# The last stage of a recurrence, experts and gated-layer kernel: banks, resident weights and the order of splits

## Chip, cores and metric

The kernel runs on one core of a Trainium2 chip. The metric is the device time of one launch in microseconds (us).

## What is computed

Inputs are float32. Three layers follow each other; the change lies in the third alone.

```
x = recurrence(r, k, v, w, u)          # 4 x 8 heads, 768 steps, dim 48 -> 3072 tokens x 384
x = x + gate * relu(x @ w1[e]) @ w2[e] # top-1 of 8 experts, where x @ w_skip > 0
h = x @ w_in                           # 3072 x 384  @ 384 x 2048
g = h * clip(h + 3, 0, 6) / 6
out = g @ w_out                        # 3072 x 2048 @ 2048 x 384
```

## The kernel before

The last stage works on six groups of 512 tokens (columns of a matmul), features on partitions. The 2048 hidden features are 16 blocks of 128. Each float32 operand is split into a high part, rounded to the type that TensorE takes (a copy on ScalarE, ACT), and a low part (a subtraction on VectorE, DVE); a product is three matmuls: high by high, high by low, low by high.

**Group 0** (first 512 tokens) is computed block by block: `hidden(f)` is nine matmuls over the three 128-row pieces of the features, into one of two banks `FP[f % 2]` (banks 0 and 1), then `out_block(f - 2)` nine more into the sums `OP[0]` (banks 4, 5, 6). Between them stand, on ACT, `raised(f)` (relu(h + 3), line 1287) and `high_of(f)` (line 1293), and on DVE `bend(f)` (min with 6, times h, line 1035) and `rest_of(f)` (the low part of g, line 1041). `hidden(f)` waits until block f - 2 is bent. **Groups 1 to 4** are done in two wide passes (`WIDE = 2`) of eight steps: a step takes two blocks p and a square of 2 x 2 pieces of x, and gets the four hidden results c11, c21, c12, c22 with seven products (Strassen-Winograd: sums of weights S1 to S4, sums of x T1 to T4, partial results p1, u2, p7, u4 copied by ACT and added by DVE) besides the two times two of the third piece (K20, K21 by K2A, K2B); bank 0 (`XB`) and bank 1, and 7, 2, 3 in the first step, hold them. Between the products stand the output blocks of the step before (`previous(j)`), so that PE has work while DVE adds. **Group 5** (the tail) is computed as group 0, with two banks.

**Weights.** `load_block(n)` on SP fetches a block of w_in and w_out (384 KB; from block 16 on the 192 KB of w_out only) into `wm_raw[n % 3]`; a load waits until block n - 3 has been split (`wol_done`) and, in group 0, its sums built (`sr_done`). `split_first(f)` splits the w_in pieces into `wa_hi[p]`, `wa_lo[p]`, p = f // 2, which stay on chip for the wide passes and the tail: three pieces of even blocks, two of odd ones (A22, K21), and four sums per pair (`split_sums`, from `s_raw`, built by POOL in `weight_sums(p)`). The third piece of an odd block, A21, is not kept: in group 0 it is split with the block of w_out in `split_out(f)` (512 columns for odd f) and used from that ring of four; for the tail it is loaded once more (line 578) into `x_sq`, split at lines 1387 and 1137 and waited for by `hidden(1)` of the tail.

**x.** `load_squares` on SP (line 525) fetches a group of 512 tokens from DRAM in four loads of many 128-byte pieces, after which `squares(n)` transposes it on DVE (three instructions); `row_sums(w)` makes T1 to T4 on DVE, and `split_rows` splits nine pieces.

**The order** is written out by hand for every engine. Group 0 on DVE and ACT, per f: `split_first(f + 2)`, `split_out(f + 1)`, `raised`/`bend(f)`, `high_of`/`rest_of(f)`, for even f `split_sums`; `squares(0)` at f = 4, `squares(1)` at 8, `row_sums(0)` at 10, splits of rows from 11 on, the last three before the first wide step. In a wide step both `split_out` follow the first bend; `squares` come at p = 2 and 4, `row_sums(1)` at p = 5, nine row splits for the second pass at p = 7: four before c21, one before the low part of the second unit, four at the end. c12 is followed by its bend, then c22. SP, in order: loads 0 to 4 of the blocks, `load_squares` of group 1, loads 5 to 9, `load_squares` of group 2, loads 10 to 15. POOL: sums of the last expert tile for the scatter (line 712), two scatters (718), which the square loads wait for, then `weight_sums(0)` to `(7)`.

Of the kernel before, what the change touches and what calls it, by code (L numbers as in the profile page):

```python
# [113 lines left out]
def build(nc, wrkv, u_in, wg_in, w1_in, w2_in, wm_in, out, xa, xb, gate_by_token):  # L114
    ctx = ExitStack()
    with ctx:
# [20 lines left out]
        logits = sb("logits", [P, UNITS, GW])  # L137
        lparts = sb("lparts", [P, UNITS, 2, GW])
# [120 lines left out]
        wo_size = [DM if i % 2 == 0 else P + DM for i in range(RING)]  # L259
        wo_hi = [part(f"wo_hi{i}", n) for i, n in enumerate(wo_size)]  # L260
        wo_lo = [part(f"wo_lo{i}", n) for i, n in enumerate(wo_size)]
# [11 lines left out]
        rel = [plain(f"rel{i}", GT) for i in range(2)]  # L273
        o_sb = plain("o_sb", KD, GT)
        p1_sb, u2_sb = plain("p1_sb", GT), plain("u2_sb", GT)
        p7_sb, u4_sb = p1_sb, u2_sb
        s_raw = plain("s_raw", 4, P)
        for p in (3, 1, 2):
            weights(p)
        a21_hi, a21_lo = xs_hi[:, 3:5, :], xs_lo[:, 3:5, :]  # L280
        a21_raw = x_sq[:, 0:2 * GT].rearrange("p (a n) -> p a n", a=2)
        A12, K20, A11, A22, K21, S1, S2, S3, S4 = range(9)
# [3 lines left out]
        TP_FIRST = [psum[:, 3, :], psum[:, 1, :], psum[:, 2, :]]  # L286
        FP = [psum[:, i, :] for i in range(2)]
# [9 lines left out]
        def regular_weights(hi, lo, f, odd_hi, odd_lo):  # L297

            p = f // 2
            if f % 2 == 0:  # L300
                return [(hi[p][:, i, :], lo[p][:, i, :]) for i in (A11, A12, K20)]
            return [(odd_hi, odd_lo)] + [(hi[p][:, i, :], lo[p][:, i, :]) for i in (A22, K21)]

        def out_weights(n):

            i = n % RING
            return wo_hi[i][:, wo_size[i] - DM:], wo_lo[i][:, wo_size[i] - DM:]
# [115 lines left out]
        a21_in = sem("a21_in")  # L423
        a21h_done = sem("a21h_done")
        a21l_done = sem("a21l_done")
# [47 lines left out]
        def _(sp):  # L473
# [104 lines left out]
            sp.dma_start(a21_raw.rearrange("p a (b c) -> p (a b) c", c=P),  # L578
                         wm_in.rearrange("p (a o) n -> p o a n", o=2)[:, 1, :, 2 * P:KD * P]).then_inc(a21_in, 16)
# [12 lines left out]
        def _(pool):  # L592
# [162 lines left out]

            pool.wait_ge(dlo_done, SB)
# [3 lines left out]
            for p in range(TWOS):  # L760
                weight_sums(p)

        @block.vector
        def _(dve):
# [219 lines left out]
            def squares(n):  # L984

                dve.wait_ge(xin_s, 16 + 16 * (P // SQ) * (n + 1))
                for k in range(KD):
                    nc.vector.transpose(x_T[:, 2 * k + n % 2, :], x_sq[:, k * GT:(k + 1) * GT]).then_inc(xt_done, 1)

            def row_sums(w):  # L990

                ready(dve, xt_done, KD * (2 * w + 2) - 1)
                b11, b12, b21, b22 = (x_T[:, i, :] for i in range(4))
                nc.vector.tensor_tensor(t_raw[0], b12, b11, ALU.subtract).then_inc(t_done, 1)
                dve.wait_ge(t_done, 4 * w + 1)
                nc.vector.tensor_tensor(t_raw[1], b22, t_raw[0], ALU.subtract).then_inc(t_done, 1)
                nc.vector.tensor_tensor(b12, b22, b12, ALU.subtract).then_inc(t_done, 1)
                dve.wait_ge(t_done, 4 * w + 3)
                nc.vector.tensor_tensor(t_raw[2], b21, t_raw[1], ALU.subtract).then_inc(t_done, 1)
# [10 lines left out]
            def split_first(f):  # L1010
                ready(dve, wmh_done, f)
                at = slice(0, 3) if f % 2 == 0 else slice(3, 5)
                n = (at.stop - at.start) * P
# [9 lines left out]
            def split_out(n):  # L1023
                ready(dve, woh_done, n)
                if n < K2:
                    at, raw = slice(0, wo_size[n % RING]), wm_raw[n % RAW][:, WF - wo_size[n % RING]:]
                else:
                    at, raw = slice(wo_size[n % RING] - DM, wo_size[n % RING]), wm_raw[n % RAW][:, 0:DM]
                nc.vector.tensor_tensor(wo_lo[n % RING][:, at], raw, wo_hi[n % RING][:, at].bitcast(F32),  # L1029
                                        ALU.subtract).then_inc(wol_done, 1)  # L1030
# [42 lines left out]

            for w in range(WIDE):
                for p in range(TWOS):
# [3 lines left out]
                    late = q > 0  # L1079
                    if late:  # L1080
                        bend(unit - 1, c[3])
# [724 lines left out]
```

## Time and profile before

| | us |
|---|---|
| median of 3 runs | 725.32 |
| lowest, highest | 724.58, 725.88 |
| the profiled execution's own time | 726.58 |
| its span, first to last instruction | 724.8 |

The profile is one execution. PE is TensorE's matmuls, PEld its weight loads, POOL is GpSimd, SPq the queue of SyncE. Times are us from the start of the span; "xN" is a number of instructions; a bracket behind an instruction gives how long its engine was idle before it and who released it.

### The profile page before, as it was taken

What the parts mean: (1) busy time and instruction counts of PE and PEld (TensorE: products, weight loads), DVE (VectorE), ACT (ScalarE), POOL (GpSimd) and SP (SyncE); (2) the same over time, 40 slices, a digit from 0 to 9 for tenths busy, and PEclk for the clock granted to TensorE, in tenths of its full rate; (3) what the DMA queues carried; (4) which work ended last, traced back from release to release, by engine and by line L of the source; (5) the groups of instructions that cost most, each with busy time, mean ns of one, the idle gap of its engine ahead of it and who ended that gap; (6) DMA issues with size and microseconds to landing.
All of it is one profiled execution on the core that took longest, in us unless ns stands there. A gap on an engine that the chain in (4) does not pass through costs nothing.

```text
span 724.8 us, 14222 instructions
## 1 busy us (share of the span) xinstructions
PE 688.5 (95%) x4957; PEld 585.0 (81%) x4957; DVE 508.2 (70%) x759; ACT 355.3 (49%) x673; POOL 168.8 (23%) x218
## 2 busy tenths in 40 slices
PE   5989898999999999989989899999999999999998
PEld 4778787779999999977768688878788888877886
DVE  6999999975877776777786566675766656565443
ACT  2324243421655566645566555455664555564443
POOL 8644444313645444433220000000000000000000
PEclk9999999999999999999999999999999999999999
DMA  8988887163665566637720233100017000023111
GB/s 336 359 312 294 286 302 261 68 238 113 229 220 209 212 223 234 222 125 128 131 77 23 82 72 55 33 23 23 22 66 131 22 23 23 22 62 121 54 45 44
DMA packets 63711, 100.11 MB, mean 138 GB/s; under 512 B 35570, under 2 KB 49582, under 8 KB 58420
## 3 DMA queue, kind: packets, MB, share of 16 engines
q1 hardware_dynamic: 53616, 83.99, 36.2%
q10 hardware_dynamic: 7236, 9.67, 3.7%
q0 software_dynamic: 2816, 5.88, 2.6%
q8 instruction: 26, 0.43, 0.3%
q14 instruction: 17, 0.14, 0.1%
HBM read 83.03 MB, written 17.32 MB: 138 GB/s over the span
## 4 chain that ended last, share of the span: by engine, by line
PE 66%; DVE 16%; issue 7%; DMA 3%; ACT 3%; POOL 2%; SPq 1%; ACTq 1%; DVEq 0%; POOLq 0%; PEldq 0%
PE psum L1574 15%; PE psum L1576 15%; PE psum L1575 15%; PE psum L1668 14%; PE psum L1479 3%; DVE attention L778 2%; DMA wm_raw<-wm_in_dram 2%; DVE attention L797 2%; DVE attention L814 1%; ACT g_hi L1293 1%; DVE attention L805 1%; DMA attention<-wrkv_dram 1%; DVE c_sb L1035 1%; DVE g_lo L1041 1%; DVE xs_lo L1004 1%
## 5 line engine op out<-in xcount | busy, mean ns | idle before, releaser
L1574 PE MATMUL psum<-g_hi,wo_hi 128*128 128x512 f32 x288 | 112.9, 392 | 0.0
L1576 PE MATMUL psum<-g_hi,wo_lo 128*128 128x512 f32 x288 | 112.8, 392 | 0.0
L1575 PE MATMUL psum<-g_lo,wo_hi 128*128 128x512 f32 x288 | 112.8, 392 | 0.0
L1041 DVE TENSOR_TENSOR g_lo<-c_sb,g_hi 128x512 fp32r<-128x512 f32 x96 | 66.5, 693 | 50.9 <-ACT g_hi L1293 50.1
L1293 ACT CAST g_hi<-c_sb 128x512 fp32r<-128x512 f32 x96 | 59.7, 621 | 69.1 <-DVE c_sb L1035 43.6
L1287 ACT ACTIVATE rel<-c_sb,three 128x512 f32<-128x512 f32 x64 | 46.3, 723 | 69.5 <-DVE c_sb L1110 34.6
L1668 PE MATMUL psum<-xs_hi,wa_hi 128*128 128x512 f32 x176 | 69.9, 397 | 4.9 <-DVE c_sb L1124 2.0
L1035 DVE SCALAR_TENSOR_TENSOR c_sb<-rel,c_sb 128x512 f32<-128x512 f32 x64 | 44.3, 693 | 38.0 <-ACT rel L1287 37.9
L1668 PE MATMUL psum<-xs_lo,wa_hi 128*128 128x512 f32 x176 | 68.6, 390 | 0.0
L1668 PE MATMUL psum<-xs_hi,wa_lo 128*128 128x512 f32 x176 | 68.6, 390 | 0.0
L1574 PEld LDWEIGHTS psum<-g_hi,wo_hi 128*128 128x128 f32 x288 | 54.5, 189 | 11.5
L1576 PEld LDWEIGHTS psum<-g_hi,wo_lo 128*128 128x128 f32 x288 | 54.4, 189 | 11.6
L1575 PEld LDWEIGHTS psum<-g_lo,wo_hi 128*128 128x128 f32 x288 | 54.5, 189 | 11.5
L1574 PE MATMUL psum<-xg_hi,w_hi 128*128 128x240 f32 x192 | 52.8, 275 | 0.4 <-DVE xg_lo L929 0.4
L1576 PE MATMUL psum<-xg_hi,w_lo 128*128 128x240 f32 x192 | 52.7, 275 | 0.0
L1575 PE MATMUL psum<-xg_lo,w_hi 128*128 128x240 f32 x192 | 52.7, 275 | 0.0
L1029 DVE TENSOR_TENSOR wo_lo<-wm_raw,wo_hi 128x384 fp32r<-128x384 f32 x64 | 36.7, 593 | 17.3 <-ACT wo_hi L1282 17.3
L1668 PEld LDWEIGHTS psum<-xs_hi,wa_hi 128*128 128x128 f32 x176 | 33.2, 188 | 15.7 <-DVE c_sb L1124 3.5
L619 POOL TENSOR_TENSOR attention<-attention 128x256 f32<-128x256 f32 x46 | 37.0, 808 | 33.5 <-PE psum L1438 19.5
L1574 PE MATMUL psum<-w_hi,h_hi 128*128 128x384 f32 x128 | 43.5, 340 | 0.0
L1575 PE MATMUL psum<-w_lo,h_hi 128*128 128x384 f32 x128 | 42.9, 335 | 0.0
L1576 PE MATMUL psum<-w_hi,h_lo 128*128 128x384 f32 x128 | 42.9, 335 | 0.0
(206 smaller groups left out, 1524.9 us busy)
## 6 DMA issues: line engine op xcount, KB each, us to landing
experts<-w_in_dram SPq DMA_DIRECT2D x17, 1536.0 KB, 7.2
attention<-wrkv_dram SPq DMA_DIRECT2D x24, 1024.0 KB, 5.1
wm_raw<-wm_in_dram SPq DMA_DIRECT2D x48, 192.0 KB, 2.4
attention<-wrkv_dram SPq DMA_DIRECT2D x24, 260.0 KB, 2.8
wm_raw<-wm_in_dram SPq DMA_DIRECT2D x16, 384.0 KB, 3.5
xa_dram<-attention ACTq DMA_DIRECT2D x24, 192.0 KB, 2.4
xb_dram<-attention ACTq DMA_DIRECT2D x24, 192.0 KB, 2.6
x_in<-xb_dram SPq DMA_DIRECT2D x20, 192.0 KB, 5.4
```

What stands on the lines that cost most here:

```text
L619: ins = nc.gpsimd.tensor_tensor(rk[s][:, 2 * i:2 * i + 2, :], r_raw[s][:, 2 * i:2 * i + 2, :], k_raw[s][:, 2 * i:2 * i + 2, :], ALU.mult)
L778: nc.vector.tensor_tensor_scan(flat(rest[c % 3])[:, ::-1], w_raw[s][:, 1:PAIRS * Q + 1][:, ::-1], flat(last1)[:, ::-1], 0.0, ALU.mult, ALU ...
L1029: nc.vector.tensor_tensor(wo_lo[n % RING][:, at], raw, wo_hi[n % RING][:, at].bitcast(F32), ALU.subtract).then_inc(wol_done, 1)
L1035: nc.vector.scalar_tensor_tensor(out=c_sb[:, u % 4, :], in0=rel[u % 2][:], scalar=6.0, in1=x, op0=ALU.min, op1=ALU.mult).then_inc(g6_done, 1)
L1041: nc.vector.tensor_tensor(g_lo[:, u % 3, :], c_sb[:, u % 4, :], g_hi[:, u % 3, :].bitcast(F32), ALU.subtract).then_inc(glo_done, 1)
L1287: nc.scalar.activation(rel[u % 2][:], x, ACT.Relu, bias=three[:, 0:1]).then_inc(rel_done, 1)
L1293: nc.scalar.copy(g_hi[:, u % 3, :], c_sb[:, u % 4, :]).then_inc(ghi_done, 1)
L1479: ins = pe.matmul(YP[outs, x, j * P:(j + 1) * P], v_sb[s][:, h * HP2:(h + 1) * HP2], att[q][:, h, :], start=(c == 0), stop=(j == 1), skip_ ...
L1574: pe.matmul(dst, a_hi, b_hi, start=first, stop=False)
L1575: pe.matmul(dst, a_hi, b_lo, start=False, stop=False)
L1576: return pe.matmul(dst, a_lo, b_hi, start=False, stop=last)
L1668: ins = pe.matmul(dst, b[p][:, a, :], y[:, x, :], start=first and i == 0, stop=i == 2, skip_group_check=True)
```

## The change

- Group 0 uses three banks for `hidden` (1, 3, 2 in turn), and `hidden(f)` waits for the bend of block f - 3. The first transposes go to banks 3, 0, 2. The first wide step no longer waits for a bend before A11·B11 (bank 0 is free) and not for c11 before S3·T3.
- `wa_hi`, `wa_lo` hold ten pieces: A21 stays on chip. `split_first` always takes 384 columns, `split_out` always 384. The tail's load and splits of A21 are gone. Room for it comes from shared memory: `rel[1]` lies on `iota_p`, `p1_sb` on `delta`, `s_raw` on the routing table.
- Group 0, per f: `raised`/`bend(f)`, `split_out(f)`, `high_of`/`rest_of(f)`, `split_first(f + 2)`, `split_sums`. `split_first(0)` and `(1)` stand before the splits of x, `(2)` behind them.
- Transposes, row sums and row splits are issued one or two per step. T1, T4, B22, K2B are split in the first step of a pass (T1, T4 before the copy of p1 when w = 0, behind the copy of p7 when w = 1; B22, K2B behind the first low part).
- In a wide step `split_out` of the first block follows the second bend, that of the second block the third; c22 is added right behind c12; in the first step the second unit's rest is behind both adds and ACT copies u4 before it raises the second unit.
- The tail: `split_out(f)` behind `rest_of(f)`.
- POOL: `weight_sums(0)` stands before the sums for the scatter.

```diff
         for p in (0, 7, 6, 5, 4):
-            wa_hi[p], wa_lo[p] = part(f"wa_hi{p}", 9, P), part(f"wa_lo{p}", 9, P)
+            wa_hi[p], wa_lo[p] = part(f"wa_hi{p}", 10, P), part(f"wa_lo{p}", 10, P)
...
-        TP_FIRST = [psum[:, 3, :], psum[:, 1, :], psum[:, 2, :]]
-        FP = [psum[:, i, :] for i in range(2)]
+        TP_FIRST = [psum[:, i, :] for i in (3, 0, 2)]
+        FP = [psum[:, i, :] for i in (1, 3, 2)]
+        FP_TAIL = [psum[:, i, :] for i in range(2)]
...
+        def hidden_weights(f):
+            forms = (A21, A22, K21) if f % 2 else (A11, A12, K20)
+            return [(wa_hi[f // 2][:, i, :], wa_lo[f // 2][:, i, :]) for i in forms]
+        def block_out(f):
+            return FP[f % 3] if f < K2 else FP_TAIL[f % 2]
...
-            ready(sp, xt_done, KD * (2 * WIDE + 1) - 1)
-            sp.dma_start(a21_raw..., wm_in...).then_inc(a21_in, 16)
...
+            weight_sums(0)
             pool.wait_ge(dlo_done, SB)
             sums(last)
             pool.wait_ge(xin_s, 16)
             scatter(last)
-            for p in range(TWOS):
+            for p in range(1, TWOS):
                 weight_sums(p)
...
             split_first(0)
+            split_first(1)
             for k in range(KD):
                 low(6 + k, TP_FIRST[k], xs_hi[:, 6 + k, :], k)
-            split_first(1)
+            split_first(2)
             split_out(0)
             for f in range(K2):
-                if f + 2 < K2:
-                    split_first(f + 2)
-                if f + 1 < K2:
-                    split_out(f + 1)
-                bend(f, FP[f % 2])
-                rest_of(f)
+                bend(f, block_out(f))
+                if f:
+                    split_out(f)
+                rest_of(f)
+                if f and f + 2 < K2:
+                    split_first(f + 2)
                 if f % 2 == 0:
                     split_sums(f // 2)
-                if f == 4:
-                    squares(0)
-                if f == 8:
-                    squares(1)
-                if f == 10:
-                    row_sums(0)
-                if f in (11, 12, 13):
-                    i = 2 * (f - 11)
-                    split_rows(0, (i, i), (i + 1, i + 1))
-            split_rows(0, (6, T4), (7, B22), (8, K2B))
+                if f in (4, 8):
+                    squares(f // 8, (0,))
+                if f in (5, 9):
+                    squares(f // 8, (1, 2))
+                if f in (10, 12):
+                    row_sum(0, 0 if f == 10 else 3)
+                if f == 11:
+                    row_sum(0, 1)
+                    row_sum(0, 2)
+                if f == 13:
+                    split_rows(0, (0, B11), (1, B21))
+                if f == 14:
+                    split_rows(0, (2, K2A))
+                if f == 15:
+                    split_rows(0, (3, T2), (4, T3))
...
+                    else:
+                        split_rows(0, (5, T1), (6, T4))
                     dve.wait_ge(p1_done, q + 1)
-                    nc.vector.tensor_tensor(c[0], y1, p1_sb[:], ALU.add).then_inc(c11_done, 1)
+                    nc.vector.tensor_tensor(c[0], y1, p1_sb, ALU.add).then_inc(c11_done, 1)
                     bend(unit, c[0])
-                    if late:
+                    if q:
                         rest_of(unit - 1)
-                    for i in range(2):
-                        split_out(wide_block(w, p, i))
                     if p == 0:
+                        if w:
+                            split_rows(w, (5, T1), (6, T4))
                         ready(dve, yf_done, K2 - 1 if w == 0 else unit - 3)
                         flush(max(2 * w - 1, 0))
...
                     rest_of(unit)
+                    if p == 0:
+                        split_rows(w, (7, B22), (8, K2B))
...
-                    if p == 5 and w < WIDE - 1:
-                        row_sums(w + 1)
-                    if p == TWOS - 1:
-                        if w < WIDE - 1:
-                            split_rows(w + 1, (0, B11), (1, B21), (2, T2), (3, T3))
+                    if p in (5, 6) and w < WIDE - 1:
+                        for i in (0, 1) if p == 5 else (2, 3):
+                            row_sum(w + 1, i)
+                    if final:
+                        split_rows(w + 1, (0, B11), (1, B21))
...
                     nc.vector.tensor_tensor(c[1], y2, u2_sb[:], ALU.add).then_inc(c21_done, 1)
-                    bend(unit + 1, c[1])
-                    rest_of(unit + 1)
+                    def rest_of_second():
+                        bend(unit + 1, c[1])
+                        if final:
+                            split_rows(w + 1, (2, K2A))
+                        if ending:
+                            low(2, x_T[:, 4, :], xs_hi[:, 2, :], KD + 9 * WIDE + 2)
+                        split_out(wide_block(w, p, 0))
+                        rest_of(unit + 1)
+                    if q:
+                        rest_of_second()
                     nc.vector.tensor_tensor(c[2], y3, u4_sb[:], ALU.add).then_inc(c12_done, 1)
-                    bend(unit + 2, c[2])
                     nc.vector.tensor_tensor(c[3], XB, p7_sb, ALU.add).then_inc(c22_done, 1)
+                    if q == 0:
+                        rest_of_second()
+                    if final:
+                        split_rows(w + 1, (3, T2), (4, T3))
+                    bend(unit + 2, c[2])
+                    split_out(wide_block(w, p, 1))
                     rest_of(unit + 2)
...
                 rest_of(u)
+                split_out(TAIL_BLOCK + f)
...
-                free(pe, g6_done, u, 2)
+                free(pe, g6_done, u, 2 if tail else 3)
...
                     if q:
                         pe.wait_ge(c22_done, q)
-                    else:
-                        ready(pe, g6_done, K2 - 2)
                     product(XB, w, p, A11, B11, True).then_inc(c11p_done, 1)
                     previous(0)
                     pe.wait_ge(p1_done, q + 1)
                     product(XB, w, p, S2, T2, False).then_inc(u2p_done, 1)
-                    pe.wait_ge(c11_done, q + 1)
+                    if q:
+                        pe.wait_ge(c11_done, q + 1)
                     product(y2, w, p, S3, T3, True).then_inc(p7p_done, 1)
```

ACT's order changes in step with DVE's.

## Rows read from the trace of the kernel before

**Rows 1.** The page's first part, TensorE: busy us, share of the span, instructions.

```profile
PE 688.5 (95%) x4957; PEld 585.0 (81%) x4957; DVE 508.2 (70%) x759; ACT 355.3 (49%) x673; POOL 168.8 (23%) x218
```

**Rows 2.** Timeline of PE, 319 to 655 us: start, length, instruction, [idle before, releaser].

```profile
319.11 0.40 PE L1576 MATMUL psum<-xs_hi,wa_lo 128*128 128x512 f32 x1
321.35 0.47 PE L1574 MATMUL psum<-xs_hi,wo_hi 128*128 128x512 f32 x1 [1.84 <-DVE wo_lo L1029]
...
330.42 0.47 PE L1574 MATMUL psum<-xs_hi,wo_hi 128*128 128x512 f32 x1 [1.07 <-DVE wo_lo L1029]
...
339.17 0.47 PE L1574 MATMUL psum<-xs_hi,wo_hi 128*128 128x512 f32 x1 [0.34 <-DVE wo_lo L1029]
...
376.40 0.47 PE L1574 MATMUL psum<-xs_hi,wo_hi 128*128 128x512 f32 x1 [2.70 <-DVE wo_lo L1029]
...
390.38 0.39 PE L1668 MATMUL psum<-xs_hi,wa_hi 128*128 128x512 f32 x1
...
406.57 0.50 PE L1668 MATMUL psum<-xs_hi,wa_hi 128*128 128x512 f32 x1 [1.97 <-DVE c_sb L1124]
...
410.93 0.51 PE L1668 MATMUL psum<-xs_hi,wa_hi 128*128 128x512 f32 x1
...
482.41 0.50 PE L1668 MATMUL psum<-xs_hi,wa_hi 128*128 128x512 f32 x1 [0.67 <-DVE c_sb L1110]
...
514.51 0.50 PE L1668 MATMUL psum<-xs_hi,wa_hi 128*128 128x512 f32 x1 [0.42 <-DVE c_sb L1110]
...
525.06 0.50 PE L1668 MATMUL psum<-xs_hi,wa_hi 128*128 128x512 f32 x1 [0.73 <-DVE c_sb L1083]
...
646.62 0.50 PE L1574 MATMUL psum<-xs_hi,wa_hi 128*128 128x512 f32 x1 [0.69 <-DVE c_sb L1124]
...
654.09 0.47 PE L1574 MATMUL psum<-xs_hi 128*128 128x512 f32 x1 [1.03 <-DVE xs_lo L1137]
```

**Rows 3.** One stretch after 321.35: window, its us, PE busy, granted clock, DMA share, GB/s.

```profile
322.40:325.80 3.40, 3.40 (x10) 0.50 0.77 226
```

**Rows 4.** Groups of instructions: busy us, mean ns, idle before; and the transposes at 431.64.

```profile
L1041 DVE TENSOR_TENSOR g_lo<-c_sb,g_hi 128x512 fp32r<-128x512 f32 x96 | 66.5, 693 | 50.9 <-ACT g_hi L1293 50.1
L1293 ACT CAST g_hi<-c_sb 128x512 fp32r<-128x512 f32 x96 | 59.7, 621 | 69.1 <-DVE c_sb L1035 43.6
L1029 DVE TENSOR_TENSOR wo_lo<-wm_raw,wo_hi 128x384 fp32r<-128x384 f32 x64 | 36.7, 593 | 17.3 <-ACT wo_hi L1282 17.3
...
431.64 1.89 DVE L988 STREAM_TRANSPOSE x_T<-x_in 128x512 f32<-128x512 f32 x3
```

**Rows 5.** Timeline of SP's queue and POOL, 310 to 322 us.

```profile
310.67 1.29 SPq L498 DMA_DIRECT2D wm_raw<-wm_in_dram  x3
...
315.03 1.89 POOL L712 TENSOR_TENSOR experts<-delta,experts 128x384 f32<-128x384 f32 x2 [10.47 <-DVE d_lo L982]
...
318.39 0.99 POOL L718 DMA_INDIRECT xb_dram<-experts,to_col  x1 [0.30 <-issue]
319.38 0.54 POOL L749 TENSOR_TENSOR s_raw<-wm_raw 128x128 f32<-128x128 f32 x1
...
320.73 0.79 POOL L752 TENSOR_TENSOR s_raw<-s_raw,wm_raw 128x128 f32<-128x128 f32 x1
321.59 0.46 POOL L754 TENSOR_TENSOR s_raw<-wm_raw,s_raw 128x128 f32<-128x128 f32 x1
```

**Rows 6.** SP's queue around the square loads (L525), and from the chain, load 10's landing.

```profile
323.14 5.90 SPq L525 DMA_DIRECT2D x_in<-xb_dram  x4
...
344.52 0.33 SPq L498 DMA_DIRECT2D wm_raw<-wm_in_dram  x1
344.90 4.79 SPq L525 DMA_DIRECT2D x_in<-xb_dram  x4
...
349.79 5.07 DMA wm_raw<-wm_in_dram
```

**Rows 7.** ACT's flush in the first wide step.

```profile
398.06 1.09 ACT L1299 ACTIVATE o_sb<-psum 128x512 f32<-128x512 f32 x2 [0.63 <-PE psum L1576]
```

More of the change, by code:

```diff
@@ L1309, in _ @@
                 high(6 + k, TP_FIRST[k])
-            split_first(1)
+            split_first(2)
             split_out(0)
             for f in range(K2):
-                if f + 2 < K2:
-                    split_first(f + 2)
-                if f + 1 < K2:
-                    split_out(f + 1)
-                ready(act, fp_done, f)
-                raised(f, FP[f % 2])
-                high_of(f)
+                ready(act, fp_done, f)
+                raised(f, block_out(f))
+                if f:
+                    split_out(f)
+                high_of(f)
+                if f and f + 2 < K2:
+                    split_first(f + 2)
                 if f % 2 == 0:
                     split_sums(f // 2)
-                if f in (11, 12, 13):
-                    split_rows(0, *((B11, B21), (K2A, T2), (T3, T1))[f - 11])
-            split_rows(0, T4, B22, K2B)
+                if f >= 13:
+                    split_rows(0, *((B11, B21), (K2A,), (T2, T3))[f - 13])
             for w in range(WIDE):
@@ L1330, in _ @@
                     unit = wide_unit(w, p, 0)
+                    final = p == TWOS - 1 and w < WIDE - 1
+                    ending = p == TWOS - 1 and w == WIDE - 1
+                    if q == 0:
+                        split_rows(0, T1, T4)
                     if p == 1 and w:
@@ L1336, in _ @@
                         act.wait_ge(c22_done, q)
[L1337 removed]
+                    nc.scalar.copy(p1_sb, XB).then_inc(p1_done, 1)
                     act.wait_ge(c11_done, q + 1)
@@ L1346, in _ @@
                     act.wait_ge(p7p_done, q + 1)
-                    nc.scalar.copy(p7_sb[:], y2).then_inc(p7_done, 1)
-                    for i in range(2):
-                        split_out(wide_block(w, p, i))
+                    nc.scalar.copy(p7_sb, y2).then_inc(p7_done, 1)
                     if p == 0:
+                        if w:
+                            split_rows(w, T1, T4)
                         ready(act, yf_done, K2 - 1 if w == 0 else unit - 3)
@@ L1353, in _ @@
                     high_of(unit)
-                    if p == TWOS - 1:
-                        if w < WIDE - 1:
-                            split_rows(w + 1, B11, B21, T2, T3)
-                        else:
-                            for k in range(2):
-                                ready(act, xt_done, KD * (2 * WIDE + 1) - 1)
-                                high(k, x_T[:, 2 * k, :])
+                    if p == 0:
+                        split_rows(w, B22, K2B)
+                    if final:
+                        split_rows(w + 1, B11, B21)
+                    if ending:
+                        ready(act, xt_done, KD * (2 * WIDE + 1) - 1)
+                        for k in range(2):
+                            high(k, x_T[:, 2 * k, :])
+                    if p == TWOS - 1:
                         act.wait_ge(c21p_done, q + 1)
-                        if w < WIDE - 1:
-                            split_rows(w + 1, K2A)
-                        else:
-                            high(2, x_T[:, 4, :])
+                    if final:
+                        split_rows(w + 1, K2A)
+                    if ending:
+                        high(2, x_T[:, 4, :])
                     act.wait_ge(c21_done, q + 1)
+                    if q == 0:
+                        act.wait_ge(u4p_done, q + 1)
+                        nc.scalar.copy(u4_sb[:], XB).then_inc(u4_done, 1)
                     raised(unit + 1, c[1])
-                    act.wait_ge(u4p_done, q + 1)
-                    nc.scalar.copy(u4_sb[:], XB).then_inc(u4_done, 1)
+                    if q:
+                        act.wait_ge(u4p_done, q + 1)
+                        nc.scalar.copy(u4_sb[:], XB).then_inc(u4_done, 1)
+                    split_out(wide_block(w, p, 0))
                     high_of(unit + 1)
@@ L1375, in _ @@
                     raised(unit + 3, c[3])
-                    if p == TWOS - 1 and w < WIDE - 1:
-                        split_rows(w + 1, T1, T4, B22, K2B)
-            split_out(TAIL_BLOCK)
             for f in range(K2):
@@ L1662, in product @@
             def product(dst, w, p, a, x, first):
-                order = (B11, B21, T2, T3, K2A, T1, T4, B22, K2B) if w else range(9)
+                order = (B11, B21, K2A, T2, T3, T1, T4, B22, K2B)
                 if p == 0:
-                    ready(pe, xlo_done, KD + 9 * w + list(order).index(x))
+                    ready(pe, xlo_done, KD + 9 * w + order.index(x))
                 for i, (b, y) in enumerate(((wa_hi, xs_hi), (wa_hi, xs_lo), (wa_lo, xs_hi))):
```

129 lines of the change are left out of this document (42 added, 87 removed).

## Prediction

> **What bounds the kernel now.** The profile's first part comes first [rows 1]: TensorE (PE) is busy 95% of the span, so only PE's idle time and slow matmuls can be won. The change touches nothing before 314 us, so the timeline of PE from there to the end is next. Matmuls of 512 columns start every 0.227 us when nothing is late (nine of them, one block or three products, take 2.04 us). Wherever two starts lie further apart, that is loss, and the releaser in brackets says who was late [rows 2]. The idle figure in the bracket is short of the loss: from 319.11 to 321.35 is 2.24 us, 2.01 more than a pitch, for an idle of 1.84, and the next matmul starts 0.07 late, so I count idle + 0.25.
>
> Three clusters. (1) The 16 hidden blocks of the first 512 tokens: the odd ones wait for the low half of their A21 weights (line 1029): hidden(1) 2.1, (3) 1.3, (5) 0.6, (9) 0.9, (13) 2.9, and hidden(7) and (11) 0.3 each without a named releaser: 8.4 us. (2) The first wide step: 4.9 us, since from its opening (390.38) to S2·T2 of the next step (410.93) 20.55 us pass and 69 matmuls need 15.64. (3) Single waits later: 0.9 (482.41), 0.7 (514.51), 0.5 and 1.0 (a pair that ends at 525.06), 0.9 (646.62), 1.3 (654.09). After three of the stalls (idle 1.84, 2.70, 1.97) the granted clock is 0.50 (1.2 GHz) for a stretch [rows 3]; matmuls there start 0.2 us further apart, and each stretch costs 1.5 us (the third lies inside cluster 2). After idle times of 1.07 and less it stayed at 2.4 GHz. In all about 22 us are lost. (Of hidden(7), (9), (11) and the first of the pair no row is shown; they repeat the pattern.)
>
> **Part 1, first 512 tokens.** Per block PE needs 4.08 us (hidden and output). DVE issues bend, low half of g, of the first-layer block, of the output block, and every second time of the sums. By the durations [rows 4] that is 0.69 + 0.69 + 0.59 + 0.59 + 0.69/2 = 2.9 us (bend and the low half of the sums as long as that of g), ACT less: neither is the bound; the stalls come from order. Before, ACT and DVE hold bend(f) behind the splits of blocks f+1 and f+2, and hidden(f+1) waits for one of them. After, bend(f) is first in the step, A21 is split with its neighbours as one 384-column piece two steps ahead, and three banks let PE run to hidden(f+2).
> Start: PE ends hidden(0) at 319.3. Block 1's first-layer split now lies before the x splits (three loads issued from 310.67 [rows 5], block 1 landed by about 315.3 at the landings of rows 6; ACT 0.5 and DVE 0.6 fit before the second x split, so no delay; bound 0 to 0.5). hidden(1), hidden(2), output(0) follow without a gap to 325.46. Block 3 reuses block 0's buffer. Its load waited for the sums, done at 322.05 [rows 5]; now for the output split of block 0 (DVE about 319.6), so it lands near 323 and its low half is there near 325.2. hidden(3) at 325.5 instead of 330.42: lead 5.0 (2.1 + 1.5 clock + 1.3).
> Then the queue of SP. Load 4 waits for the output split of block 1, now inside step 1: by the chain raise, bend, high, low, sums, raise, bend, split from 319.5 it ends near 324.0 (before, load 4 went right behind load 3). Behind it stand the four transposed-square loads and load 5. The second set of squares shows the same sequence: load at 344.52, squares 344.90 for 4.79, load at 349.79, landed 5.07 later, 10.3 us in all [rows 6]. So load 5 lands at 324.0 + 10.3 = 334.3 (with the first set's 5.90 us at 335.5), plus ACT and DVE 1.1: 335.5. hidden(5) could go at 325.5 + 8.16 = 333.6: it stalls 1.9 (3.0), and I take one slow stretch behind it, 1.5. Before it started at 339.17, so the lead is 3.7, after the slow stretch 2.2.
> The moved sums of block 0 delay this if at all: POOL's four operations now run before the two sums for the scatter (315.03, 1.89 us) and the scatters (318.39 the second). At the durations of 319.38 to 322.05 that is 2.7 us [rows 5], the second scatter goes at 321.1 and lands by 323.6, under the 324.0 of load 4: nothing, up to 1 us. The four operations lie beside DVE's two-input subtractions and took up to 0.79 there against 0.46 of the last, at 321.59. The Trainium skill (GPSIMD Engine Reference, Specifications) says that GpSimd's path to SBUF is shared with VectorE, contended when DVE has two inputs there; the rows agree, and by it the move costs the scatter 2.7 instead of 1.8 us.
> From block 5 on load n is released one step later, in step n-3 after its bend. It lands 3.1 to 5.2 us later, and release, landing, split (0.4), raise (0.7), bend and split (1.3) must fit in two steps of 8.16: 5.5 to 7.6. They do; the second squares, released by the transposes in step 5, put load 10 at about 351, landing 356, needed at 357. So hidden(7), (9), (11), (13) lose nothing: 0.3 + 0.9 + 0.3 + 2.9 and the slow stretch 1.6 make 6.1. Lead at the wide opening: 2.2 + 6.1 = **8.3** (opening at 382.1).
>
> **Part 2, first wide step.** With t = 0 at the opening: output(15) ends at 7.5. DVE and ACT then flush and take g of unit 16; before, ACT was through the flush and at high(16) 0.97 after its start at 398.06 [rows 7]. B22 and K2B are split only behind that: high K2B to 10.3, low to 11.2. PE needs K2B at 9.5: a **new wait of 1.7**. The adds c12 and c22 now go ahead of bends: c22 at 14.1, A11·B11 of the next step at 14.6, no wait where 1.97 idle stood. But ACT works off raise(17), high(17), raise(18), high(18), raise(19) behind c22, each in turn with a bend of DVE, so the copy of p1 ends at 18.4, and S2·T2 waits for it: 18.5 instead of 20.55. Whether the 1.7 brings a slow stretch hardly matters, since p1 sets the point. **Gain 2.0** (bounds 0.5 to 3).
> **Part 3, later steps.** Row sums two and two: before, four (0.7 each, like every 512-column subtraction) ahead of c21 stalled PE 0.9; squares (1.89 [rows 4]) there stalled nothing and two sums take 1.4: 0.9 gained. Step 7: two splits before c21 instead of four: 0.7 gained. Start of w = 1: T2 and T3 precede bend(30), p1 is on time; T1, T4 come after the copy of p7: T1's low half about 0.8 late for S1·T1, c21 about 0.4 late behind B22, K2B: 1.3 in place of 1.5. Together 0.9. Last step: c22 right behind c12, not behind a bend that waits 0.76 for its raise: 0.9. A21 for the tail is on chip: its load, 128x1024 splits and the stall at 654.09 go: 1.3. The last output split comes after the last low half: 0.1 worse. **Sum 3.9.** Output splits come later in each wide step, and with them the loads and the squares: these land about 8 us after their issue (9.5 behind a store), some 2 to 3 us before their transposes. That cover gone, PE would wait by what is missing, at three places.
>
> **Sum**: 8.3 + 2.0 + 3.9 = 14.2 (terms' bounds 10 to 17). Against the profiled execution's own 726.58: 712.4. The median of the runs, 725.32, lies 1.26 lower; the prediction stands against it: **711.0**.
>
> **Rivals.** (A) hidden(5) brings no slow stretch or lands in time. For it: idle of 1.07 brought none, and the first squares would meet only one block load. Against: 1.84 did. Gain 16 to 17.5, 708 to 709.5. The Trainium skill (TensorE: Matmul & The Clock Gate, What's actually happening) calls the slow state the default that recent activity lifts; by it a lone stall in dense work need not drop the clock, and this rival would be the one. (B) The wide stage gives back: the squares come too late, or B22, K2B and p1 hold PE longer than worked out, as every splitting now stands inside a chain of ACT and DVE. Parts 2 and 3 give 2 instead of 6: 715. (C) The change does not do what it says in the first stage: PE is held by DVE's order and landings, not by banks, and stalls move from odd to other blocks; parts 2 and 3 alone: 725.3 - 6 = 719.4. Against it: the named releaser at the odd blocks is the A21 split that goes. (D) Slower: the ring of three buffers, each load released a step later, becomes the clock of the first stage. Two steps take landing + 2.4; with 13 such loads 14 us are eaten when two steps last 8.16 + 2.2, so from a landing of 8 us on, every time; at 9 us the kernel is some 3 us slower, 728. The largest here was 5.2, beside squares.
>
> **How the numbers follow.** Forecast 0.58, A 0.18, B 0.13, C 0.05, D 0.03, none of these (nearly no change) 0.03. About 0.2% (1.4 us) is what a measurement of this kernel can tell from no change. Faster 0.94, same 0.03, slower 0.03. Range 707.5 to 716: it takes in the forecast, most of A and B.
>
> **What would show it.** Right: no stall of PE at hidden(1) and (3), one of about 2 us at hidden(5) whose split waits for a DMA, the wide opening near 382, a wait on a low x split (K2B) some 9.5 us behind it, then one on the copy of p1, none at the tail's hidden(0) and (1). Wrong: landings over 5.5 us in many steps, PE waiting on DVE at even blocks, or squares' transposes that wait for DMA in steps 2 or 4.

## The result, and the profile after

| | before | after | forecast |
|---|---|---|---|
| median of 5 runs, us | 725.32 | 718.51 (716.44 to 720.12) | 711.0 (707.5 to 716.0) |
| the profiled execution, us | 726.58 | 718.51 | 712.4 |
| its span; mean granted clock | 724.8; 0.993 | 716.7; 0.995 | |

The ratio is 0.9901 (95% interval 0.9878 to 0.9924): faster, as the interval lies below 1, but by a little under half of what was forecast, and outside the range. A second set of six runs gave 0.9931 [0.9912, 0.9950]. Profile against profile, 8.07 us are gained where 14.2 were forecast.

The page's first part of the changed kernel, and TensorE's share of the chain:

```profile
PE 684.4 (95%) x4957; PEld 583.9 (81%) x4957; DVE 505.8 (71%) x758; ACT 351.3 (49%) x672; POOL 170.8 (24%) x218
...
PE 72%; DVE 12%; issue 7%; DMA 3%; ACT 2%; POOL 2%; SPq 1%; ACTq 0%; DVEq 0%; POOLq 0%; PEldq 0%
```

As in [rows 1] PE is busy 95% with the same 4957 matmuls, so the loss again is in the places where it starts late. The timeline of PE of the changed kernel, where [rows 2] stood before:

```profile
325.97 0.47 PE L1578 MATMUL psum<-xs_hi,wa_hi 128*128 128x512 f32 x1
...
336.94 0.47 PE L1578 MATMUL psum<-xs_hi,wa_hi 128*128 128x512 f32 x1 [2.53 <-DVE wa_lo L1003]
...
383.51 0.39 PE L1662 MATMUL psum<-xs_hi,wa_hi 128*128 128x512 f32 x1
...
394.77 0.50 PE L1662 MATMUL psum<-xs_hi,wa_hi 128*128 128x512 f32 x1 [1.57 <-DVE xs_lo L994]
...
402.23 0.50 PE L1662 MATMUL psum<-xs_hi,wa_hi 128*128 128x512 f32 x1 [0.86 <-ACT delta L1337]
...
516.56 0.47 PE L1662 MATMUL psum<-xs_hi,wa_hi 128*128 128x512 f32 x1 [0.55 <-DVE xs_lo L994]
...
531.71 0.50 PE L1662 MATMUL psum<-xs_hi,wa_hi 128*128 128x512 f32 x1 [2.63 <-ACT delta L1337]
...
639.62 0.47 PE L1578 MATMUL psum<-xs_hi,wa_hi 128*128 128x512 f32 x1 [0.42 <-issue]
```

In order: hidden(3), hidden(5), the wide opening, K20·K2B, S2·T2 of the second wide step, S1·T1 of w = 1, S2·T2 of the step after it, and the tail's hidden(0). The stalls at the odd blocks are gone but for hidden(5). Two stretches at half the clock are left; both stand behind the longest idle times. The windows of the changed kernel there (window, its us, PE busy, granted clock, DMA share, GB/s), as in [rows 3]:

```profile
338.50:341.90 3.40, 3.40 (x10) 0.52 0.42 116
533.00:536.40 3.40, 3.40 (x9) 0.51 0.00 0
```

**Where the time went.** The lead over the kernel before, forecast and measured by starts of the same matmuls:

| up to | forecast | measured | from |
|---|---|---|---|
| wide opening | 8.3 | 6.9 | 390.38 - 383.51 |
| S2·T2 of the next step | 10.3 | 8.7 | 410.93 - 402.23 |
| the last matmul | 14.2 | 8.1 | 721.30 - 713.23 |

Behind 402.23 the forecast gives 3.9 more, and the trace takes 0.6 away. The stall at 531.71 was not foreseen: idle 2.63 + 0.25, and 1.5 for the slow stretch, 4.4 us. That is the miss. Its chain in the changed kernel's timeline of ACT, DVE and SP's queue:

```profile
516.10 1.09 ACT L1295 ACTIVATE o_sb<-psum 128x512 f32<-128x512 f32 x2
516.93 0.69 DVE L1032 TENSOR_SCALAR o_sb<-psum 128x512 f32<-128x512 f32 x1
...
525.12 0.55 DVE L1015 TENSOR_TENSOR wo_lo<-wm_raw,wo_hi 128x384 fp32r<-128x384 f32 x1
...
522.49 3.54 SPq L491 DMA_DIRECT2D wm_raw<-wm_in_dram  x2
526.13 0.39 SPq L524 DMA_DIRECT2D out_dram<-o_sb  x1
...
530.10 1.09 ACT L1295 ACTIVATE o_sb<-psum 128x512 f32<-128x512 f32 x2 [3.61 <-DMA out_dram<-o_sb]
531.07 0.59 ACT L1337 COPY delta<-psum 128x512 f32<-128x512 f32 x1
```

The output block is flushed into o_sb by 517.6. The row at 522.49 is loads n+3 and n+4 (n is the first block of w = 1), the second of which leaves at 525.7, when the output split that it waits for has ended (525.12 + 0.55). SP issues the store behind it, at 526.13. ACT's next flush needs o_sb empty and waits 3.61 for the landing of that store; the copy of p1 stands behind the flush, and S2·T2 behind the copy. In the kernel before, the same stretch:

```profile
527.69 1.03 DVE L1029 TENSOR_TENSOR wo_lo<-wm_raw,wo_hi 128x384 fp32r<-128x384 f32 x2 [0.60 <-ACT wo_hi L1282]
...
528.13 1.09 ACT L1299 ACTIVATE o_sb<-psum 128x512 f32<-128x512 f32 x2
528.63 0.68 DVE L1047 TENSOR_SCALAR o_sb<-psum 128x512 f32<-128x512 f32 x1
529.39 0.39 SPq L531 DMA_DIRECT2D out_dram<-o_sb  x1
...
537.49 1.06 ACT L1299 ACTIVATE o_sb<-psum 128x512 f32<-128x512 f32 x2
```

The store left as soon as the flush ended (529.31), and the next flush at 537.49 found o_sb empty. **Theory:** SP's list in a pass is load n to n+4, store(1), load n+5. Load n+4 takes the buffer of block n+1, whose output split the change moves from behind the first bend of the step to behind the third. So the store, queued behind load n+4, goes 8.5 us behind its flush. In the first pass it is late too (flush from 391.19, store at 401.36), but there no second flush follows in the pass. In the tail ACT's second flush waits for a late store too, and PE does not wait with it:

```profile
656.55 1.09 ACT L1295 ACTIVATE o_sb<-psum 128x512 f32<-128x512 f32 x2 [5.34 <-DMA out_dram<-o_sb]
```

**Rival:** the start of w = 1 is late by itself, because the row splits of S1·T1 (0.55 idle at 516.56) hold ACT and DVE.

### The profile page after: what moved, and what is told of

Same layout as the page of the kernel before. It is cut to its first block, busy times and chain, and to the rows that moved or that the text cites. A ratio compares the mean times of both kernels' runs of the same rounds, so it can differ in the third digit from the quotient of the medians.

```text
span 716.7 us, 14217 instructions
## 1 busy us (share of the span) xinstructions
PE 684.4 (95%) x4957; PEld 583.9 (81%) x4957; DVE 505.8 (71%) x758; ACT 351.3 (49%) x672; POOL 170.8 (24%) x218
## 3 DMA queue, kind: packets, MB, share of 16 engines
q0 software_dynamic: 2816, 5.88, 2.7%
## 4 chain that ended last, share of the span: by engine, by line
PE 72%; DVE 12%; issue 7%; DMA 3%; ACT 2%; POOL 2%; SPq 1%; ACTq 0%; DVEq 0%; POOLq 0%; PEldq 0%
PE psum L1578 17%; PE psum L1579 17%; PE psum L1580 17%; PE psum L1662 14%; PE psum L1483 3%; DVE attention L769 3%; DVE attention L788 2%; DVE attention L805 2%; DVE attention L796 1%; DMA attention<-wrkv_dram 1%; POOL attention L609 1%; PE psum L1495 1%; SPq L518 1%; PE psum L1432 1%; DVE c_sb L1020 1%
## 5 line engine op out<-in xcount | busy, mean ns | idle before, releaser
L1662 PE MATMUL psum<-xs_hi,wa_hi 128*128 128x512 f32 x176 | 69.4, 394 | 5.6 <-ACT delta L1337 3.5
L1578 PE MATMUL psum<-xs_hi,wa_hi 128*128 128x512 f32 x96 | 38.0, 396 | 3.1 <-DVE wa_lo L1003 2.5
L1283 ACT ACTIVATE rel<-c_sb,three 128x512 f32<-128x512 f32 x32 | 23.2, 724 | 33.8 <-DVE c_sb L1121 20.9
L1240 ACT CAST w_hi<-experts 128x768 fp32r<-128x768 f32 x32 | 26.5, 829 | 26.9 <-PE psum L1580 23.9
```

The lines of the kernel that those rows point to most:

```text
L1240: nc.scalar.copy(w2_hi[:, blk, :], w2_raw[:, blk, :]).then_inc(w2h_done, 1)
L1283: nc.scalar.activation(rel[u % 2][:], x, ACT.Relu, bias=three[:, 0:1]).then_inc(rel_done, 1)
L1578: pe.matmul(dst, a_hi, b_hi, start=first, stop=False)
L1662: ins = pe.matmul(dst, b[p][:, a, :], y[:, x, :], start=first and i == 0, stop=i == 2, skip_group_check=True)
```

## The experiments

Each is the changed kernel with the edit shown, unless it says otherwise. Three sets of runs were made, each with the kernel before beside it (medians 724.77, 723.93 and 724.34 us); a ratio is against that.

**r0_after**, the changed kernel again.

> The changed kernel again, as the control on the same chip. Both theories: 716 to 720 us; the wait of S2·T2 on the copy of p1 in the second step of the second pass (531.7 in the profile after) is there in every run, since it comes from the order of queues and not from chance. Runs differ by 1.5 us steps with the number of slow stretches.

719.06 us (717.07 to 721.16), 0.9931. Both stalls are there again, in PE's timeline of this run:

```profile
337.14 0.47 PE L1578 MATMUL psum<-xs_hi,wa_hi 128*128 128x512 f32 x1 [3.43 <-DVE wa_lo L1003]
...
532.15 0.50 PE L1662 MATMUL psum<-xs_hi,wa_hi 128*128 128x512 f32 x1 [2.85 <-ACT delta L1337]
```

**e1_store**, the store two places earlier in SP's list, ahead of loads n+3 and n+4, nothing else.

```diff
-                for i in range(5):
+                for i in range(3):
                     load_block(n + i)
                 store(max(2 * w - 1, 0))
-                load_block(n + 5)
+                for i in range(3, 6):
+                    load_block(n + i)
```

> SP issues the store of a finished group behind three loads of the pass and not behind five. Theory (the store is late because load n + 4 waits for an output split that the change moved to the step's end; ACT's flush of the next group waits for the store's landing, and p1, S2·T2 and PE stand behind the flush): the store goes at about 518 instead of 526, the flush at 530 has its place by 526, the stall of 2.8 us and the slow stretch behind it (1.5) are gone: 4.3 us less than the changed kernel, about 714. Rival (the row splits T1, T4, B22, K2B in the first step of the pass keep ACT and DVE late): under 1 us less, PE still waits 2 to 3 us for p1 in the second step.

713.29 us (712.29 to 715.86), 0.9856 [0.9836, 0.9876]: 5.8 us less than r0_after. SP's queue and ACT in this run:

```profile
517.10 0.40 SPq L524 DMA_DIRECT2D out_dram<-o_sb  x1
...
521.90 15.34 SPq L491 DMA_DIRECT2D wm_raw<-wm_in_dram  x3
...
525.80 1.06 ACT L1296 ACTIVATE o_sb<-psum 128x512 f32<-128x512 f32 x2
526.76 0.58 ACT L1338 COPY delta<-psum 128x512 f32<-128x512 f32 x1
```

The store leaves 9 us earlier, the flush waits for nothing (no bracket), and PE has no wait there. From the wide opening (382.93) to the last matmul (708.02) 325.1 us pass, where the changed kernel's profile has 329.7 (383.51 to 713.23): 4.6 less. The rest of the 5.8 between the medians is not the store's by any row of these profiles. The rival would have kept the stall. The theory holds.

**e2_outs**, the same cause from the other end: SP's list stays, and both output splits of the first step of pass 2 (the first of w = 1) come ahead of its flush, on DVE and on ACT.

```diff
+                    if q == TWOS:
+                        for i in range(2):
+                            split_out(wide_block(w, p, i))
                     if p == 0:
                         if w:
                             split_rows(w, (5, T1), (6, T4))
...
-                        split_out(wide_block(w, p, 0))
+                        if q != TWOS:
+                            split_out(wide_block(w, p, 0))
```

(The second split likewise, and both again in ACT's list.)

> The same link cut at its other end: both output splits of the first step of pass 2 stand where they stood before the change (ahead of the flush), SP's order as in the changed kernel. Theory of the store: load n + 4 is released by about 517, the store goes by 518 to 519, the stall at 531.7 is gone with its slow stretch; the splits ahead of T1 and T4 make the wait for T1 longer by up to 1 us: 3.3 to 4.3 us less than the changed kernel. Rival (row splits): more work ahead of T1, so 1 us slower than the changed kernel.

Ratio 0.9854 [0.9833, 0.9876], from four runs between 712.80 and 716.54; a fifth execution took 3785.69 us. It is left out of the ratio, and what befell it is not known. PE, SP's queue and ACT in this run:

```profile
519.19 0.47 PE L1672 MATMUL psum<-xs_hi,wa_hi 128*128 128x512 f32 x1 [1.39 <-DVE xs_lo L994]
...
520.32 0.40 SPq L524 DMA_DIRECT2D out_dram<-o_sb  x1
...
528.99 1.06 ACT L1300 ACTIVATE o_sb<-psum 128x512 f32<-128x512 f32 x2
```

With the split early the store is early and the flush free again, at the price of 0.8 us more wait for T1 at 519.19. The place of the splits sets the store's time, through loads n+3 and n+4.

**e3_mix**, for hidden(5): load 5 between the second and third of the four square loads.

```diff
-            load_squares(GT)
-            for n in range(CLEAR, 10):
+            load_squares(GT, (0, 1))
+            load_block(CLEAR)
+            load_squares(GT, (2, 3))
+            for n in range(CLEAR + 1, 10):
                 load_block(n)
```

> Load 5 stands between the second and the third of the four square loads of group 1. Theory (hidden(5) waits because load 5 is queued behind 5.9 us of square loads): load 5 goes at about 327.5 to 328 and lands by 332.5, hidden(5) has no stall (2.9 us) and no slow stretch (1.5): 4.4 us less; load 6 now stands behind the squares and may cost hidden(6) up to 1.5 with a slow stretch: 1.5 to 4.4 us less than the changed kernel. Rival (DMA engines are full with the squares' small packets whatever the order): load 5 lands no earlier than 335, no gain.

715.46 us (714.46 to 715.91), 0.9873 [0.9856, 0.9889], 3.6 less than r0_after. First the changed kernel's own queue and cast, then this run's queue, cast and PE:

```profile
324.73 5.88 SPq L518 DMA_DIRECT2D x_in<-xb_dram  x4
...
330.73 16.46 SPq L491 DMA_DIRECT2D wm_raw<-wm_in_dram  x5
...
335.41 0.51 ACT L1267 CAST wa_hi<-wm_raw 128x384 fp32r<-128x384 f32 x1 [4.61 <-DMA wm_raw<-wm_in_dram]
```

```profile
324.20 1.47 SPq L518 DMA_DIRECT2D x_in<-xb_dram  x2
...
326.67 1.04 SPq L491 DMA_DIRECT2D wm_raw<-wm_in_dram  x1
327.76 1.55 SPq L518 DMA_DIRECT2D x_in<-xb_dram  x2
...
344.29 4.72 SPq L518 DMA_DIRECT2D x_in<-xb_dram  x4
...
354.74 0.51 ACT L1269 CAST wa_hi<-wm_raw 128x384 fp32r<-128x384 f32 x1 [4.35 <-DMA wm_raw<-wm_in_dram]
355.99 0.47 PE L1580 MATMUL psum<-xs_hi,wa_hi 128*128 128x512 f32 x1 [1.58 <-DVE wa_lo L1005]
```

Load 5 leaves 4.1 us earlier and hidden(5) doesn't wait; the wide opening is at 380.58 instead of 383.51 (0.5 of this is an earlier start of the stage). Four square loads in a row took 5.88 us of the queue, the same four in two pairs 1.47 + 1.55. But with the lead not lost at hidden(5), hidden(10) meets the second set, which does to load 10 what the first did to load 5. One edit uncovers the next.

**e4_k2b**: in the first wide step alone, the splits of B22 and K2B between the copy of p7 and the flush, on ACT and DVE.

```diff
+                        if w == 0:
+                            split_rows(w, (7, B22), (8, K2B))
                         ready(dve, yf_done, K2 - 1 if w == 0 else unit - 3)
...
-                    if p == 0:
+                    if p == 0 and w:
                         split_rows(w, (7, B22), (8, K2B))
```

> In the first wide step alone, B22 and K2B are split between the copy of p7 and the flush (ACT and DVE stood idle there for 1.5 to 2 us) and not behind the flush. Theory (PE's wait of 1.7 at K20·K2B is the two row splits behind the flush, and the wait of 1.0 at S2·T2 of the next step is ACT's chain behind c22, which starts from c21): the 1.7 goes, c21 comes 1.4 us sooner, the second wait becomes 1.0 to 2 us, since ACT's chain of raise, high and copy is as long as before: 1.0 to 2.5 us less than the changed kernel. Rival (flush and output sums hold that point whatever the splits do): nothing, within 0.5 us.

715.60 us (715.30 to 716.97), 0.9881 [0.9864, 0.9897]; the changed kernel's own runs gave 718.51 and 719.06 in other sets. PE in this run:

```profile
395.29 0.50 PE L1666 MATMUL psum<-xs_hi,wa_hi 128*128 128x512 f32 x1 [0.23 <-ACT u_sb L1375]
...
401.38 0.50 PE L1666 MATMUL psum<-xs_hi,wa_hi 128*128 128x512 f32 x1 [0.86 <-ACT delta L1339]
```

From the opening (384.02) to S2·T2 17.36 us pass instead of 18.72, 1.4 less. The forecast held that p1 alone sets that point whatever K2B does; it doesn't, the two waits add. The medians differ by about 3, since this profile, and by their clocks most of these runs, have fewer slow stretches: behind the stall at S2·T2 of w = 1, which is there as before, the clock stayed at 2.4 GHz (window, its us, PE busy, granted clock, DMA share, GB/s):

```profile
530.93 0.50 PE L1666 MATMUL psum<-xs_hi,wa_hi 128*128 128x512 f32 x1 [2.71 <-ACT delta L1339]
```

```profile
532.00:535.40 3.40, 3.40 (x16) 1.00 0.00 0
```

That this edit spared the stretch is not shown.

**e5_pool**: the sums of block 0 on POOL behind the scatters again, as before the change.

> POOL's sums of block 0 go back behind the scatters, the rest as changed. Theory (the moved sums were worth nothing at the scatter, but give load 3 its release early): sums are done at about 322.1 and not 317.4, so load 3 goes 2.4 us later and lands at 325.5, hidden(3) waits about 2.5 us with or without a slow stretch, load 4, the squares and load 5 hardly move (load 4 waits for the output split of block 1): hidden(5)'s own wait shrinks by about as much, 0 to 2 us slower than the changed kernel. Rival (the move delays scatter and squares): 1 to 2 us faster.

716.19 us (714.25 to 719.30), 0.9891 [0.9867, 0.9915]: not slower, against the expectation. PE in this run:

```profile
326.04 0.47 PE L1577 MATMUL psum<-xs_hi,wa_hi 128*128 128x512 f32 x1 [1.03 <-DVE wa_lo L1002]
...
336.03 0.47 PE L1577 MATMUL psum<-xs_hi,wa_hi 128*128 128x512 f32 x1 [1.55 <-DVE wa_lo L1002]
```

Load 3 comes later and hidden(3) waits, as expected; hidden(5) then waits 1.0 less, no slow stretch follows, and the opening is at 381.06 instead of 383.51 (0.7 of this is an earlier start of the stage, the rest about one slow stretch). A long wait had become two short ones. Whether the slow stretch was spared by the split wait or by luck of the execution, one profile can't say.

**e6_banks**: two banks for the first 512 tokens instead of three.

```diff
-    FP = [psum[:, i, :] for i in (1, 3, 2)]
+    FP = [psum[:, i, :] for i in (1, 3)]
...
-            return FP[f % 3] if f < K2 else FP_TAIL[f % 2]
+            return FP[f % 2] if f < K2 else FP_TAIL[f % 2]
...
-                free(pe, g6_done, u, 2 if tail else 3)
+                free(pe, g6_done, u, 2)
```

> Two banks for the first 512 tokens in the changed kernel, all else as changed. Theory (the order of the splits ended the waits at odd blocks, and bend(f - 2) is 4 us ahead of hidden(f) anyway): no change, within 1 us of the changed kernel. Rival (the third bank is what lets PE run ahead): the stalls come back at several blocks, 4 to 8 us slower.

717.61 us (716.50 to 718.54), 0.9902 [0.9885, 0.9919], the changed kernel's own ratio. The third bank is worth nothing that these runs can tell; the first stage's gain does not come from it.

**c2_all**: e1_store, e3_mix (also with load 10 between the halves of the second squares) and e4_k2b together.

> Store behind three loads, load 5 and load 10 each between the halves of the square loads, and B22 and K2B ahead of the flush in the first wide step. If the three causes are separate their gains add: 4.3 to 5 (store) + 3 to 4.5 (hidden 5) + 1 to 2.5 (K2B) below the changed kernel: 708 to 710. If they overlap (one slow stretch shared, or a later wait takes over): 711 to 713.

707.79 us (707.36 to 708.77), 0.9773 [0.9756, 0.9789], and again as **c2_again** 708.93 us (707.85 to 709.42), 0.9777 [0.9764, 0.9791].

> The combined version once more, as the control of this call: 707 to 709 us.

The timeline of PE in c2_all, all starts behind 320 us with more than 0.20 us of idle time ahead of them:

```profile
390.03 0.50 PE L1671 MATMUL psum<-xs_hi,wa_hi 128*128 128x512 f32 x1 [0.22 <-ACT u_sb L1380]
...
396.13 0.50 PE L1671 MATMUL psum<-xs_hi,wa_hi 128*128 128x512 f32 x1 [0.87 <-ACT delta L1344]
...
510.46 0.47 PE L1671 MATMUL psum<-xs_hi,wa_hi 128*128 128x512 f32 x1 [0.56 <-DVE xs_lo L999]
...
628.88 0.47 PE L1587 MATMUL psum<-xs_hi,wa_hi 128*128 128x512 f32 x1 [0.42 <-issue]
```

No idle time above 0.87, a granted clock of 1.000 over the span, and runs within 1.4 us. The gains add: from the wide opening (378.76) to the last matmul (702.51) 323.8 us pass, 6.0 less than in the changed kernel's profile, which is e1_store's 4.6 and e4_k2b's 1.4. The result is 16 us (15 in c2_again) below the kernel before, 1 to 2 more than the prediction had expected of the change itself.

**c3_more**: c2_all, and the tail's hidden(0) and (1) don't wait for a bend, and ACT splits T1 of w = 1 ahead of the copy of p7.

> The combined version with two more waits cut: hidden(0) and hidden(1) of the tail no longer wait for the bends of the two units before (their banks are guarded by c22 already), and in the first step of pass 2 ACT splits T1 ahead of the copy of p7. Theory (the idle 0.42 ahead of the tail's hidden(0) is the bend of the third unit, which the change moved behind c22, and the 0.56 ahead of S1·T1 is T1's split behind the copy of p7): both go, 0.6 + 0.6 = 1.2 us less, about 706.6. Rival (c22 itself and the chain of DVE hold both places): nothing.

707.97 us (707.21 to 708.29), 0.9766 [0.9753, 0.9779]. The waits of 0.56 and 0.42 are gone from the trace, but by medians it is 1.0 less than c2_again and the intervals overlap.

**e8_pool_c3**: c3_more with POOL's order of e5_pool.

> The version c3_more with POOL's sums of block 0 behind the scatters, as before the change. Theory (the early sums release load 3 early, and in the changed kernel the stall at hidden(5) swallowed that gain): hidden(3) waits about 1 us, nothing later takes it back now, so 0.8 to 1.3 us slower than c3_more. Rival (the early sums are worth nothing anywhere): within 0.3 us of c3_more.

708.22 us (707.51 to 708.94), 0.9774 [0.9760, 0.9787]. hidden(3) waits 0.92, as its row in this run's timeline of PE says,

```profile
326.85 0.47 PE L1588 MATMUL psum<-xs_hi,wa_hi 128*128 128x512 f32 x1 [0.92 <-DVE wa_lo L1007]
```

yet the opening is at 379.97 in both. That is against the expectation: 0.25 us by medians is not told from nothing, and the early sums are worth nothing measurable here, with hidden(5) cured or not.

**e7_before_mix**: the kernel before, with loads 5 and 10 between the halves of their square loads. It asks whether SP's queue alone was what held the first stage.

> The kernel before the change, only with load 5 and load 10 each between the halves of the square loads. Theory (before the change the stalls of odd blocks come from ACT and DVE holding bend(f) behind splits that wait for loads): the waits at hidden(5) and (9), 1.5 us together, shrink, hidden(1), hidden(13) with their slow stretches and the wide waits stay: 1 to 2 us less than before. Rival (the queue of SP is the whole of it): 6 us less, as much as the change gave.

723.98 us (722.79 to 725.56, 11 runs), 0.9997 [0.9987, 1.0008]: nothing, where 1 to 2 us were expected. PE in this run:

```profile
321.00 0.47 PE L1578 MATMUL psum<-xs_hi,wo_hi 128*128 128x512 f32 x1 [1.83 <-DVE wo_lo L1033]
...
329.96 0.77 PE L1578 MATMUL psum<-xs_hi,wo_hi 128*128 128x512 f32 x1 [2.58 <-DVE wo_lo L1033]
...
374.67 0.47 PE L1578 MATMUL psum<-xs_hi,wo_hi 128*128 128x512 f32 x1 [2.27 <-DVE wo_lo L1033]
...
383.84 0.47 PE L1578 MATMUL psum<-xs_hi,wo_hi 128*128 128x512 f32 x1 [0.73 <-DVE wo_lo L1033]
```

The waits at hidden(5) and (9) are gone, but that at (3) has grown from 1.07 to 2.58, and one of 0.73 at hidden(15) is new; that at (13) is 2.27 instead of 2.70. SP's queue alone did not hold that stage. Neither did the banks (e6_banks) nor POOL's order (e5_pool), which leaves the order of the splits, with that of A21, as what the change gained there. This is by elimination: no run puts the old order back.

## Why the prediction was wrong, point by point

**What bounds the kernel; stalls at the odd blocks.** Right: hidden(1), (9) and (13) wait no more, hidden(3) starts at 325.97 (forecast 325.5). The part that it gave to the three banks was wrong: e6_banks takes the third away at no cost. Rival C said that DVE's order and not the banks holds PE, which these runs bear out, but not its conclusion that the first stage keeps its time: the lead at the opening is 6.9. (Two sums of this part are 0.1 high by their own terms: 2.1 + 1.5 + 1.3 is 4.9, and 0.3 + 0.9 + 0.3 + 2.9 + 1.6 is 6.0.)

**hidden(5).** The mechanism was right, the size taken from the wrong end. The forecast took the squares at the 4.79 us of the second set [rows 6], and gave a stall of 1.9, or 3.0 with the first set's 5.90. It was the first set that stood there: 5.88, a stall of 2.8. The issue time is not the whole of it: in r0_after the squares took 5.25, but load 5, issued at 329.44, landed only by 335.62 (6.2 us, against 4.7 in the changed kernel's first profile), and the idle time was 3.43. The slow stretch of 1.5 came as forecast, so rival A (none) did not happen. Lead at the opening 6.9 instead of 8.3: 1.0 for this, 0.4 for hidden(3).

**POOL's moved sums.** The second scatter went at 320.80 (forecast 321.1, before 318.39), 2.4 us later. The Trainium skill (GPSIMD Engine Reference, Specifications) has GpSimd and VectorE share a path to SBUF that is contended when DVE has two inputs; the 2.4 lies between the 1.8 and 2.7 that the forecast gave without and with it, and decides for neither. Neither would change the time: e5_pool and e8_pool_c3.

**First wide step.** New wait on K2B 1.8 (forecast 1.7), S2·T2 18.72 behind the opening (18.5): gain 1.8 for 2.0. Right in size, wrong in one reason: removing the K2B wait gave 1.4 (e4_k2b), so p1 doesn't set the point alone.

**Later steps: the step that failed.** The forecast said "Output splits come later in each wide step, and with them the loads and the squares", and priced the squares' landing. The third thing in that queue, the store, was named only as an addend ("9.5 behind a store"), never asked for its own waiters. The store's landing frees o_sb for ACT's next flush, and p1 stands behind that flush. Cost 4.4 in the profile, out of the 6.1 by which the 14.2 was too high; 4.6 between the profiles of e1_store and the changed kernel; by medians of a set 5.8 (e1_store) and 4.6 (e2_outs, median of its four runs). The sum had nothing for it. The squares themselves were never late (no transpose waited for a DMA), so rival B named the right stage and the wrong work. Small terms: the start of w = 1 gained 0.8 where 0.2 was forecast (T1's wait 0.8 came, c21's didn't), the tail 0.3 where 0.9 was (hidden(0) now needs the bend that went behind c22; without that wait, in c3_more, the 0.42 is gone), the others 0.9, 0.7 and 1.3 as forecast. Sum behind 402.23: 0.9 + 0.7 + 0.8 + 0.3 + 1.3 - 0.1 - 4.4 = -0.5, measured -0.6.

**Rival D** (a ring that lags, 728) did not happen: after hidden(5) PE waited for no load in the changed kernel, and one cast on ACT did (1.82 at 357.00, load 10).

## What to carry to other kernels

When a step that frees a buffer is moved, walk the whole list of the queue that waits for it: every transfer behind the waiting one moves too, and for each ask who waits for its landing, stores included. Put a store ahead of loads that have time. Where a transfer appears twice in a trace with two durations, price it by the occurrence that stands where the change puts it.

## What the runs showed of the hardware that was not expected

The length of a single idle time did not decide whether a slow stretch followed. In the last stage of these profiles sixteen idle times of PE between 1.84 [rows 2] and 3.56 us were followed by a stretch at 1.2 GHz, but 1.83 and 2.27 in e7_before_mix and 2.71 in e4_k2b were not; this window of e7_before_mix (columns as above) lies behind the 2.27:

```profile
375.00:378.40 3.40, 3.40 (x16) 1.00 0.18 58
```

Idle of 1.58 and less never was. Most stretches cost about 1.6 us, the one in e2_outs, behind 3.56, some 2.7. The runs of one kernel lie in steps of about 1.6: r0_after had one at 717.07 (mean clock 0.997), three from 718.84 to 719.20 (0.995) and two near 721 (0.993), while c2_all, with no idle above 0.9, had a clock of 1.000 in every run and spread over 1.4 us only. The Trainium skill (TensorE: Matmul & The Clock Gate, What's actually happening) says that the default is the throttled state and that recent activity lifts it. These rows agree in so far as a lone idle time of the same length may or may not cost the clock (2.70 did in the kernel before, 2.71 in e4_k2b did not), depending on more than itself. What they don't show is what else it depends on.

Four DMAs of the square form (L518) issued in a row took 4.0 to 6.2 us of SP's queue (4.14 at 442.88 in the changed kernel, 6.16 at 540.55 in e4_k2b), two in a row 1.5 to 1.8, once 2.8 (c2_again, 328.53), so the last two of four are the costly ones; the runs don't show what they wait for.
